# Attention and a mixture of experts in one kernel: engine copies for two row blocks of the first head pair's second head, preparation units in steps 0, 1, 2 and 4, and a GpSimd drain in the last expert

### Which function is being tuned?

```python
q_bits = (np.einsum('bhsd,dk->bhsk', q, proj) > 0)      # the same for k
mask = q_bucket[:, :, :, None] == k_bucket[:, :, None, :]
scores = scale * np.matmul(q, k.transpose(0, 1, 3, 2))
scores = np.where(mask, scores, -1000000000.0)
attn = softmax(scores)
x = (attn @ v).transpose(0, 2, 1, 3).reshape(B * S, H * D)
# then, for each token: the expert with the largest logit of x @ w_gate,
# up to `capacity` tokens for each expert, and
out[i] = gate_w[i] * (np.maximum(x[i] @ w1[e], 0) @ w2[e])
```

### Which lines change?

In pair 0, GpSimd and ScalarE copy two of the second head's three blocks, behind their copies for the first head; the third (`split[64:128, 2:4]` to `lo_hi`) stays a DMA, now alone, with its own semaphore. In all pairs the fourth preparation unit moves from step 3 to step 4, on TensorE, ScalarE and VectorE. For the last expert GpSimd drains before it waits for the scaled rows. The counts of the waits follow.

```diff
+    PREP_STEPS = (0, 1, 2, 4)
-    FIRST0, FIRST1 = 7, 4
+    FIRST0, FIRST1 = 7, 6
...
             sp.wait_ge(s.low_ready, UNITS)
-            move_parts(0, 1)
+            dst, src = part_moves(0, 1)[1]
+            sp.dma_start(dst, src).then_inc(s.first_part, 16)
             load_v(0, 0)
             load_qk(2, 0)
...
             gp.wait_ge(s.low_ready, 2)
-            gp.tensor_copy(lo_hi[0][0:D, :, 0], split[0:D, 0:2].bitcast(fp32)).then_inc(s.first_h0, 1)
+            for h in range(2):
+                gp.tensor_copy(lo_hi[0][0:D, :, h], split[D * h:D * h + D, 0:2].bitcast(fp32))\
+                    .then_inc((s.first_h0, s.first_h1)[h], 1)
...
                 if not first:
                     gp.wait_ge(s.y_scattered, e * 16 * ST)
+                if e == E - 1:
+                    gp.drain()
+                if not first:
                     gp.wait_ge(s.y_scaled, e * ST)
...
                         act.wait_ge(s.first_h0, FIRST0)
+                        act.wait_ge(s.first_h1, FIRST1)
+                        act.wait_ge(s.first_part, 16)
                     else:
                         act.wait_ge(s.parts_h0, i * PARTS - PARTS)
-                    act.wait_ge(s.parts_h1, i * PARTS)
+                        act.wait_ge(s.parts_h1, i * PARTS - PARTS)
...
-                    if nxt and t < UNITS:
-                        prep_high(i + 1, t, prep_ps)
+                    if nxt and t in PREP_STEPS:
+                        prep_high(i + 1, PREP_STEPS.index(t), prep_ps)
...
             act.wait_ge(s.high_ready, UNITS)
-            act.activation(hi_mask[0][0:D, :, 0], split[0:D, 1:3].bitcast(fp32), ACT.Copy).then_inc(s.first_h0, 1)
+            for h in range(2):
+                act.activation(hi_mask[0][0:D, :, h], split[D * h:D * h + D, 1:3].bitcast(fp32), ACT.Copy)\
+                    .then_inc((s.first_h0, s.first_h1)[h], 1)
...
-                    if nxt and t < UNITS:
-                        prep_low(i + 1, t, prep_ps)
+                    if nxt and t in PREP_STEPS:
+                        prep_low(i + 1, PREP_STEPS.index(t), prep_ps)
...
                 elif t == 1:
-                    pe.wait_ge(s.parts_h1, i * PARTS + PARTS)
                     if first:
                         pe.wait_ge(s.first_h1, FIRST1)
+                        pe.wait_ge(s.first_part, 16)
                     else:
+                        pe.wait_ge(s.parts_h1, i * PARTS)
                         pe.wait_ge(s.masks_h1, i * MASKS1)
...
-                    if nxt and t < UNITS:
-                        prep_unit(i + 1, t, 1 - par, tails)
+                    if nxt and t in PREP_STEPS:
+                        prep_unit(i + 1, PREP_STEPS.index(t), 1 - par, tails)
```

More of the change, by code:

```diff
@@ L191, in build_program @@
         names = """rows_zeroed const_g const_v const_d zeroed q_even q_odd k_even k_odd proj_loaded v_loaded
-            prep_T high_ready low_ready bits_ps bits_sbuf whole_ready masks_done first_h0 first_h1 parts_h0 parts_h1 masks_h0
+            prep_T high_ready low_ready bits_ps bits_sbuf whole_ready masks_done first_h0 first_h1 first_part parts_h0 parts_h1 masks_h0
             masks_h1 scores_ready max_done bias_ready
@@ L821, in _ @@
             ve.wait_ge(s.parts_h0, (PAIRS - 1) * PARTS)
-            ve.wait_ge(s.parts_h1, PAIRS * PARTS)
+            ve.wait_ge(s.parts_h1, (PAIRS - 1) * PARTS)
             ve.wait_ge(s.masks_h0, (PAIRS - 1) * MASKS0)
```

### What did one profiled run look like?

How to read it: one execution, slowest core, us unless ns; L and a number is a source line. 1 busy time by engine, 2 the same in 40 slices (tenths; PEclk the granted TensorE clock), 3 DMA queues, 4 the chain that set the end, 5 groups by cost and what they waited for, 6 DMA issues and landing times.

```text
span 482.2 us, 8673 instructions
## 1 busy us (share of the span) xinstructions
PE 451.5 (94%) x2922; PEld 350.8 (73%) x2923; DVE 339.9 (70%) x705; ACT 265.0 (55%) x555; POOL 67.9 (14%) x81
## 2 busy tenths in 40 slices
PE   5789999999999999989998679999999999999994
PEld 2566677677766767757765339898989898989983
DVE  4697777777777787797785747676868585858540
ACT  3575756666665665665664416464637373737330
POOL 7110202002011030110220320001010101010101
PEclk9899999999999999999999899999999999999998
DMA  6866477756776699546452162939293938374200
GB/s 137 192 136 155 94 150 225 163 143 186 169 230 138 144 346 198 169 95 151 167 181 94 66 211 117 324 109 355 84 352 99 334 106 326 128 295 147 106 0 30
DMA packets 58676, 82.62 MB, mean 171 GB/s; under 512 B 29351, under 2 KB 32407, under 8 KB 58648
## 3 DMA queue, kind: packets, MB, share of 16 engines
q1 hardware_dynamic: 54552, 75.56, 54.6%
q0 software_dynamic: 2240, 6.31, 3.4%
q10 hardware_dynamic: 1856, 0.40, 0.4%
HBM read 47.24 MB, written 16.81 MB: 133 GB/s over the span
## 4 chain that ended last, share of the span: by engine, by line
PE 82%; DVE 7%; DMA 4%; ACT 3%; issue 2%; POOL 1%; ACTq 0%; SPq 0%; POOLq 0%; DVEq 0%
PE score_ps L1106 19%; PE score_ps L1121 19%; PE pv_ps L983 13%; PE score_ps L955 12%; PE pT_ps L968 12%; DVE one_negmax L674 2%; ACT probs L482 2%; PE prep_ps L1000 1%; PE prep_ps L898 1%; PE pT_ps L1091 1%; DMA hi_mask<-split 1%; PE prep_ps L1001 1%; DVE probsT L687 1%; DVE split L641 1%; PE prep_ps L919 1%
## 5 line engine op out<-in xcount | busy, mean ns | idle before, releaser
L674 DVE TENSOR_REDUCE one_negmax<-score_ps 128x1 f32<-128x768 f32 x96 | 91.2, 950 | 15.5 <-PE score_ps L955 15.1
L482 ACT ACTIVATE probs<-score_ps,exp_coef 128x768 f32<-128x768 f32 x96 | 95.5, 994 | 5.7 <-DVE exp_coef L677 4.9
L494 ACT ACTIVATE probsT<-pT_ps 128x384 f32<-128x384 f32 x96 | 47.4, 494 | 82.6 <-PE pT_ps L968 82.6
L968 PEld LDWEIGHTS pT_ps<-ident,probs 128*128 128x128 f32 x576 | 65.1, 141 | 34.6 <-issue 25.0
L968 PE MATMUL pT_ps<-ident,probs 128*128 128x128 f32 x576 | 81.9, 279 | 4.6 <-DVE probsT L687 4.6
L983 PE MATMUL pv_ps<-probsT,v_in 128*64 128x384 f32 x384 | 72.5, 499 | 0.7 <-ACT xT_half L502 0.7
L687 DVE COPY probsT<-pT_ps 128x384 f32<-128x384 f32 x96 | 53.1, 553 | 22.9 <-PE pT_ps L968 22.2
L955 PE MATMUL score_ps<-hi_mask 128*128 128x384 f32 x192 | 58.0, 383 | 5.1 <-DMA hi_mask<-split 2.7
L577 ACT ACTIVATE w_hi<-w_raw 128x512 fp32r<-128x512 f32 x64 | 40.0, 624 | 35.1 <-PE score_ps L1121 35.1
L406 POOL TENSOR_TENSOR whole<-split 128x384 f32<-128x384 f32 x28 | 28.1, 1005 | 171.7 <-DVE split L641 171.7
L1121 PE MATMUL score_ps<-w_hi,h_hi 128*128 128x512 f32 x128 | 51.0, 399 | 0.0
(11 more groups left out here) (129 smaller groups left out, 597.5 us busy)
## 6 DMA issues: line engine op xcount, KB each, us to landing
w_raw<-in_moe_w SPq DMA_DIRECT2D x16, 2048.0 KB, 8.5
lo_hi<-split SPq DMA_DIRECT2D x30, 384.0 KB, 6.5
dispatch<-zero_row SPq DMA_DIRECT2D x6, 1028.0 KB, 6.1
hi_mask<-split SPq DMA_DIRECT2D x15, 384.0 KB, 6.8
slots<-dispatch SPq DMA_DIRECT2D x8, 514.0 KB, 3.7
q_in<-in_q SPq DMA_DIRECT2D x32, 96.0 KB, 2.9
v_in<-in_v SPq DMA_DIRECT2D x8, 384.0 KB, 3.6
out_moe<-zero_row SPq DMA_DIRECT2D x6, 512.0 KB, 6.5
```

The lines of the kernel that those rows point to most:

```text
L482: act.activation(probs[:, t % NP, :].rearrange("p (a c) -> p a c", a=2), score_ps[t % 2][:, :, 0:HALF], ACT.Exp, bias=exp_coef[:, t, 1:2], ...
L494: act.activation(probsT[:, j // JH, h, JH:J, (j % JH) * P:(j % JH + 1) * P], pT_ps[1][:, 0:HALF].rearrange("p (a c) -> p a c", a=JH), ACT. ...
L674: ve.tensor_reduce(one_negmax[:, t, 1:2], score_ps[t % 2][:, :, 0:HALF], AX.XY, ALU.max, negate=True).then_inc(s.max_done, 1)
L968: last = pe.transpose(pT_ps[bank_n][:, a * P:(a + 1) * P], probs[:, t % NP, kt * P:(kt + 1) * P], ident[:])
```

### How fast was the old version?

| | |
|---|---|
| time, median of three runs | 484.49 us (483.71 to 485.18) |
| the profiled execution | 484.08 us, its span 482.2 us |
| TensorE busy | 451.5 us, 94% of the span |
| VectorE, ScalarE, GpSimd busy | 339.9, 265.0, 67.9 us |
| chain that ended last, share by engine | PE 82%, DVE 7%, DMA 4%, ACT 3%, issue 2% |
| 14.00 to 18.60 us: TensorE busy | 1.31 of 4.60 us, granted clock 1.00 |
| 18.60 to 24.00 us: TensorE busy | 5.20 of 5.40 us, granted clock 0.68 |
| 58.90 to 89.80 us (one later pair): TensorE busy | 30.66 of 30.90 us, granted clock 1.00 |

### Faster or slower?

New time over old: 0.9882, so faster.

The kernel with the change takes 478.4 us (median of 476.44 to 479.79), the kernel before beside it 484.84 us (median): the medians differ by 6.4 us. The ratio of the times is 0.9882, 95% interval 0.9856 to 0.9907, which on 484.84 us is 5.7 us less (4.5 to 7.0). The forecast of 482.2 us, with 480.4 to 484.6 as its range, had the direction and about two fifths of the size. The profiled execution took 479.79 us; its span is 477.9 us, against 482.2 us before.

What follows compares the result with a forecast made beforehand. The prediction took TensorE's 2.68 us wait for block DMAs at pair 0's start as the main loss: -2.5 for it, +1.0 for pair 1's masks, -0.8 for exponentials, sum -2.3 us, so 482.2 us, range 480.4 to 484.6.

Steps and rivals of the forecast that it cites:

- the drain falls into a wait of 14 us and gives nothing: Last expert, GpSimd: the added drain is hidden in a wait of 14 us and gains nothing.
- the wait of the second head's step: Start of pair 0: TensorE's 2.68 us wait for block DMAs before step 1 mostly goes, counted as 2.5 us.
- up to 1 us more might go if TensorE's clock stayed up behind the wait: Pair 0, behind the wait: granted clock 1.00 instead of 0.68 gives up to 1 us more; none counted.
- a wait of about 1 us in pair 1: Pair 1, step 0: later block DMAs delay the masks, so about 1 us comes back.
- a margin large enough in all later pairs: Pairs after pair 1: masks have about 4 us to spare, so the delay of 2 us fits.
- ScalarE's late exponential: Step 5: it holds TensorE 0.24 us; the moved unit frees ScalarE in step 3, at most 1.4 us, 0.8 counted.
- The prediction's own sum for it: Moved unit: 1.0 us lost to pair 1's wait, 0.8 us gained over six pairs from ScalarE's exponential.

### Why was the prediction right in direction and too small?

**The main cause of the outcome.** Two parts made the change faster, by 6.4 us between the medians and by 5.7 us (4.5 to 7.0) by the ratio of the times: the copies in pair 0 and the drain. With the copies alone the kernel took 481.08 against 484.38 us, by the ratio 4.0 us less (2.9 to 5.2), and with the drain alone 482.44 against 484.38 us, 2.3 us less (1.5 to 3.1). The moved preparation unit alone made no difference that can be measured (484.03 against 484.38 us, ratio 0.9983 to 1.0005).

**The drain: the step that failed.** The prediction said that the drain falls into a wait of 14 us and gives nothing. The first half is right: it took 2194 ns, and the wait shrank from 14.02 to 11.83 us. The conclusion is wrong, because the program ends with a GpSimd drain anyway, behind the last scatter, on the path that sets the end. The text ahead of the prediction gave all of the 6.3 us behind the last scaling to the last scatter; 2.4 of them were this drain. It took 2421 ns when 28 indirect DMAs had been issued since the drain before it, 1418 ns with 16, and 274 ns with 2: about 80 ns for each (from 2 to 28 it is 2147 ns for 26). A drain placed earlier took all but the last two off it, 2.15 us, and the span behind the last scaling fell by 2.14 us. A rival, that one more instruction merely moved the code behind it, fell: with the drain put behind the scatters to the expert slots, which is one more instruction too, the last drain took 1418 ns, between the two values. Another, that all instructions of GpSimd count and not the indirect DMAs, does not fit: from 3 to 24 of them since the drain before the time rises by 1144 ns, from 24 to 78 by only 1003 ns. All these DMAs move 128 rows, so whether DMAs or rows count is open. The Trainium skill, "VectorE: DVE Perf Modes", section "The DRAIN you can't avoid", tells of drains from the preamble and postamble that take a constant 12 ns or so on all five engines; if this closing drain is one of them, the trace disagrees for GpSimd, with 274 to 2421 ns, and the measurement decides. The prediction could have seen it: before the change, the last scatter had landed near 479.1 us, and the span went on to 482.2 us, with that drain from 479.6 us for 2.4 us.

**The copies: right, and the clock mis-sized.** The prediction took 2.5 us for the wait of the second head's step; the traces show 2.46 us. It also said that up to 1 us more might go if TensorE's clock stayed up behind the wait, and counted none. This is the second step that failed: the clock gave 1.3 us. Before, TensorE stood 2.68 us and was then granted half of its clock, 1.2 of 2.4 GHz, from 20.1 to 23.5 us; the stretch of 18.6 to 24 us shows 0.68. With the copies it shows 1.00, and two steps there take 3.83 instead of 5.15 us. All four traces with the full wait show half speed at this place, the three without it do not. With two matmuls put into the wait of the kernel before and the DMA left as it was, the clock stayed at 1.00 in the trace and the same two steps took 3.76 us, so in the trace it is the clock and not another order of the engines. The time of that kernel does not confirm it (483.28 against 483.56 us, ratio 0.9970 to 1.0023). The Trainium skill, "TensorE: Matmul & The Clock Gate", section "HAM oscillation — how this bites in real kernels", describes waits for a DMA after which the engine runs at half speed; the trace agrees, with half speed behind waits of 2.3 to 2.7 us that are shorter than those it tells of.

**The masks: the wait foreseen, its size partly luck.** The prediction expected a wait of about 1 us in pair 1, since the mask DMAs queue behind block DMAs that are now sent later, and a margin large enough in all later pairs. The kernel with the change waits 0.83 us there and in no later pair; with the moved unit alone, where nothing starts earlier, it waits 1.37 us. But the prediction's own terms, a gain of 2.5 us for TensorE, of 0.6 us for the DMAs and 0.30 us to spare, make 1.6 us and not 1. What it left out is that the moved unit delays TensorE too: counted from step 3, the masks are issued 1.9 us later, and TensorE without the wait reaches pair 1 0.7 us later; 1.9 less 0.7 and less the 0.3 to spare is near the 0.83 us measured. With the wait that is the 1.55 us that the moved unit costs up to pair 1.

**The moved unit: net right, its parts larger.** The prediction counted 0.8 us of gain over six pairs from ScalarE's late exponential, at most 1.4. Pairs 1 to 5 gave 2.08 us, 0.42 each, more than the 0.24 us of idle time that the row showed. TensorE's waits for the exponentials fell from 1.8 to 0.6 us from 36 to 250 us, which is the prediction's mechanism and explains 1.2 us; where the rest comes from is not shown. Pair 6, where VectorE also does the routing, gave 0.46 us back, while TensorE's waits for VectorE's copies rose from 2.3 to 2.9 us. With the 1.55 us of pair 1 the sum is -0.07 us. The prediction's own sum for it, +1.0 - 0.8 us, had it nearly right. In the time of the whole change its share stays open: without it the copies and the drain measured 5.0 us less (3.6 to 6.3), with it 5.7 (4.5 to 7.0).

**The sum.** -2.3 us as forecast, -2.15 for the drain and -1.3 for the clock make -5.75 us; the intervals of the trace make -5.99 us, and the time says -5.7 by the ratio (4.5 to 7.0 us less) and -6.4 between the medians.

### What carries over to other kernels?

Look at the last microseconds of a span as at any other stage: here GpSimd closed with a drain that took 2.4 us behind 28 indirect DMAs, and an earlier drain in a wait took 2.15 us of that off the end. When a change removes a wait of TensorE, price the granted clock of the stretch behind the wait too, by the same matmuls at either level: here it was 1.3 us beside a wait of 2.5. When data are ready later, compare the last transfer that the issuing engine sends behind them, not the first, with the step that needs it: here the masks, issued 1.9 us later, held pair 1 for 0.83 us. And count what the moved work does to the waiting engine itself.

### What did the runs show of the hardware?

- GpSimd's drain took 274 ns behind 2 indirect DMAs of 128 rows, 1418 behind 16, 2194 behind 26 and 2421 behind 28. Put behind scatters that were not done, it took 7469 ns.
- TensorE stood 2.3 to 2.7 us for the block DMA in four traces, and in all four the granted clock fell to half: in three for 3.4 us after TensorE had work again, in the fourth for 6.8 us from within the wait. With an idle time of 0.59 us in the same place it did not fall, in one trace.
- Executions differ at the start: pair 0's first maximum came between 15.61 and 17.20 us in the eight traces, and among the five whose work up to there is unchanged at 15.61 as well as at 16.96 us. The cause is not shown. Differences of the copies are clearer counted from there than from the start of the span.
